# Fused attention and two mixing blocks: value blocks halved on GpSimd, angle weights loaded once and split on GpSimd

**Profiler page.** How to read it: one execution, slowest core, us unless ns; L and a number is a source line. 1 busy time by engine, 2 the same in 40 slices (tenths; PEclk the granted TensorE clock), 3 DMA queues, 4 the chain that set the end, 5 groups by cost and what they waited for, 6 DMA issues and landing times.

```text
span 368.9 us, 6229 instructions
## 1 busy us (share of the span) xinstructions
PE 349.1 (95%) x2496; PEld 307.5 (83%) x2496; DVE 256.2 (69%) x477; ACT 176.4 (48%) x279; POOL 175.9 (48%) x101
## 2 busy tenths in 40 slices
PE   7779879999999999999999999999999999979996
PEld 3667667877799999999988888888888999977885
DVE  3889986899779999998523223325993859996222
ACT  1779998799964335460442325136443523322000
POOL 2475733898869000424529984019200045996000
PEclk9989999999999999999999999999999999999999
DMA  7999959000000000300302226000000300001222
GB/s 254 413 404 407 384 184 356 0 1 2 1 2 0 2 0 0 115 0 2 100 0 59 57 57 258 0 0 2 0 0 2 114 0 2 1 0 59 85 108 93
DMA packets 10685, 32.48 MB, mean 88 GB/s; under 512 B 1312, under 2 KB 2592, under 8 KB 9888
## 3 DMA queue, kind: packets, MB, share of 16 engines
q1 hardware_dynamic: 10656, 32.07, 23.6%
HBM read 28.92 MB, written 3.15 MB: 87 GB/s over the span
## 4 chain that ended last, share of the span: by engine, by line
PE 58%; DVE 18%; ACT 10%; POOL 5%; issue 5%; DMA 1%; SPq 0%; DVEq 0%; ACTq 0%
PE ps L1329 38%; PE ps L1470 4%; PE ps L1471 3%; PE ps L1472 3%; POOL gl L721 3%; ACT probs L741 2%; DVE resid L1129 2%; DVE probs L1002 2%; DVE y L1118 2%; PE ps L1540 2%; PE ps L1539 2%; PE ps L1538 2%; POOL wol L727 2%; PE ps L1348 2%; DMA vt<-v_t 1%
## 5 line engine op out<-in xcount | busy, mean ns | idle before, releaser
L741 ACT ACTIVATE probs<-probs,negmax 128x120 f32<-128x120 f32 x96 | 30.3, 385 | 10.0 <-DVE negmax L1002 10.0
L1129 DVE TENSOR_TENSOR resid<-resid,ps 128x384 f32<-128x384 f32 (+3 forms) x28 | 25.2, 945 | 6.7 <-PE ps L1472 6.7
L1192 DVE SCALAR_TENSOR_TENSOR resid<-ps,resid 128x512 f32<-128x512 f32 x12 | 8.3, 692 | 24.1 <-PE ps L1329 24.1
L1470 PE MATMUL ps<-w1h,x 128*128 128x384 f32 x72 | 24.1, 335 | 0.6 <-issue 0.6
L1470 PE MATMUL ps<-w0h,zh 128*128 128x384 f32 x72 | 24.2, 337 | 0.4 <-DVE t1l L1135 0.4
L1201 DVE BATCH_NORM_STATS2 stats<-vraw 128x6 f32<-128x512 f32 x12 | 8.3, 694 | 22.6 <-ACT vraw L912 22.6
L1319 DVE TENSOR_TENSOR resid<-resid,ps 128x512 f32<-128x512 f32 x12 | 8.2, 687 | 21.6 <-PE ps L1329 21.6
L677 POOL TENSOR_TENSOR ul<-resid,uh 128x2048 fp32r<-128x2048 f32 x3 | 14.1, 4704 | 16.6 <-ACT uh L883 16.6
L1229 DVE SCALAR_TENSOR_TENSOR acc<-ps,gln,acc 128x384 f32<-128x384 f32 (+1 forms) x28 | 18.6, 721 | 4.5 <-PE ps L1540 4.5
L692 POOL TENSOR_TENSOR g_t3l<-g_t,g_wh 128x1152 fp32r<-128x1152 f32 x1 | 2.7, 2692 | 39.2 <-ACT g_wh L896 39.2
L1329 PE MATMUL ps<-gh,woh 128*128 128x512 f32 x48 | 18.8, 391 | 2.8 <-POOL gl L721 2.8
(11 more groups left out here) (212 smaller groups left out, 1174.6 us busy)
## 6 DMA issues: line engine op xcount, KB each, us to landing
vs<-v_win SPq DMA_DIRECT2D x8, 780.0 KB, 8.5
kt<-k_t SPq DMA_DIRECT2D x8, 400.0 KB, 7.0
qs<-q_t SPq DMA_DIRECT2D x8, 384.0 KB, 5.7
vt<-v_t SPq DMA_DIRECT2D x8, 384.0 KB, 6.7
out<-resid SPq DMA_DIRECT2D x12, 256.0 KB, 2.0
t<-w_tokr SPq DMA_DIRECT2D x2, 1152.0 KB, 8.2
raw_in<-w_in SPq DMA_DIRECT2D x8, 256.0 KB, 2.7
g_t<-w_sg SPq DMA_DIRECT2D x3, 576.0 KB, 7.1
```

What stands on the lines that cost most here:

```text
L741: last = act.activation(p, p, ACT.Exp, bias=negmax[s][:, j:j + 1], scale=-1.0)
L1129: dve.tensor_tensor(into, into, ps[:, TOK_BANKS[q][n], 0:CH].unsqueeze(1).broadcast_to([P, len(range(first, end, step)), CH]), ALU.add).th ...
L1192: dve.scalar_tensor_tensor(out=wide_tile(resid, k, c), in0=bank_b(k)[:, 0:WIDE], scalar=0.0, in1=wide_tile(resid, k, c), op0=ALU.max, op1= ...
L1470: pe.matmul(dst, zh_q[:, z], wh_q[:, w], start=j == 0, stop=False)
```

**Old kernel.**

- median of 3 runs: 371.6 us (370.37 to 372.12)
- profiled execution, its own time: 370.88 us
- its span: 368.9 us
- PE / DVE / ACT / POOL busy, share of the span: 95% / 69% / 48% / 48%
- 40 to 45 us: PE, DVE, ACT, POOL busy of 5.00 us: 4.23, 4.93, 4.82, 2.88
- same stretch, share of the DMA engines, GB/s: 1.02, 403
- 60 to 70 us: PE busy of 10.00 us: 10.00
- granted clock of TensorE, 20 to 25, 25 to 30, 30 to 35 us: 0.95, 0.71, 1.00
- first matmul of the angle products: at 59.41 us

**Reference program.**

```python
def _attn_ref(q, k, v):
    block, window = (32, 16)
    nb = S // block                                            # 24 blocks
    k_sum = k.reshape(B, H, nb, block, D).max(axis=3)
    v_sum = v.reshape(B, H, nb, block, D).mean(axis=3)
    scores_l = scale * np.matmul(q, k.transpose(0, 1, 3, 2))   # kept where |i - j| < window
    scores_s = scale * np.einsum('bhsd,bhnd->bhsn', q, k_sum) + np.log(block)
    scores_all = np.concatenate([scores_l_m, scores_s], axis=-1)
    a = softmax(scores_all)
    return np.matmul(a, np.concatenate([v, v_sum], axis=2))

def _moe_ref(x, w_theta, w_tok_r, w_tok_i, w_ch):
    theta = x @ w_theta                                        # the "angle" product, 1536x512 by 512x512
    zr, zi = x * np.cos(theta), x * np.sin(theta)
    u = x + w_tok_r @ zr + w_tok_i @ zi                        # per batch, over tokens
    return u + np.maximum(u @ w_ch, 0.0)
# a third block follows: gelu, layer norm, gating over tokens, w_out
```

**Modification.** For pairs 2 to 7 GpSimd adds the two halves of each block of 32 values (768 columns to 384) into a new tile `vhalf`, and VectorE's reduction reads these 384 columns. In GpSimd's program this stands between the copy of the key windows and the spreading of the key maxima; the next load of the values waits for it, from pair 4's on. The eight loads of w_theta become one of 1 MB, issued behind all loads of the attention; ScalarE's rounding of it is gone, and GpSimd rounds and splits it in four parts of 512 columns, two at the end of each of its last two pair steps. SyncE's loads of the token weights no longer have the w_theta loads, and the wait for a free staging tile, in front of them.

```diff
--- before.py
+++ after.py
@@ -78,8 +78,7 @@
 TOK_BANKS = (BANKS_A, BANKS_B, BANKS_A, BANKS_B, BANKS_A, BANKS_B, BANKS_A)
 TOK_INTO = ((0, 4, 1), (0, 1, 1), (2, 3, 1), (1, 4, 1), (1, 4, 2), (1, 2, 1), (2, 4, 1))
 N_TOK = len(TOK_INTO)
-W_ATT = KD * DM // 8
-JOBS_ATT, JOBS_IN = 8, 8
+JOBS_ATT, JOBS_IN = 4, 8
 J_IN = JOBS_ATT
 J_SG = J_IN + JOBS_IN
 
@@ -168,6 +167,8 @@
         den = at("den", 173952, QTILES)
         rden = at("rden", 174016, QTILES)
         kmax = [at(f"kmax{s}", 174080 + 96 * s, NBLK) for s in range(2)]
+        vhalf = [at(f"vhalf{s}", 174272 + 1536 * s, S // 2) for s in range(2)]
+        wtw = at("wtw", 69632, KD * DM)
         kt = [at(f"kt{s}", 196608 + 3200 * s, KPAD) for s in range(2)]
 
         wch = at("wch", 36864, KD * DM, F32R)
@@ -237,7 +238,9 @@
         kmax_found = sem("kmax_found")
         kmax_done = sem("kmax_done")
         windows_done = sem("windows_done")
+        vhalf_made = sem("vhalf_made")
         vsum_made = sem("vsum_made")
+        w_att_in = sem("w_att_in")
         vmean_done = sem("vmean_done")
         scores_done = sem("scores_done")
         masked_done = sem("masked_done")
@@ -379,7 +382,7 @@
         def pieces(stage, n):
 
             if stage == "att":
-                return [(wth, wtl, n * W_ATT, W_ATT, 0)]
+                return [(wth, wtl, n * DM, DM, n * DM)]
             hi, low = {"in_u": (wuh, wul), "in_v": (wvh, wvl)}[stage]
             return [(hi, low, n * DM, DM, 0)]
 
@@ -387,7 +390,7 @@
 
         def staged(stage, s):
 
-            return raw_in[s] if stage in ("in_u", "in_v") else raw[s]
+            return wtw if stage == "att" else raw_in[s] if stage in ("in_u", "in_v") else raw[s]
 
         def z_part(t, h):
             return t[:, h * Z_HALF:(h + 1) * Z_HALF]
@@ -496,7 +499,6 @@
             sp.wait_ge(vsum_made, 1)
             load_vt((2, 0, 1))
             load_v(1)
-            load_w(w_att, 0, 0, 0, W_ATT)
 
             def step(pair, more, more2):
                 i, s, _ = pair
@@ -505,7 +507,10 @@
                     sp.wait_ge(kmax_done, i + 2)
                     sp.wait_ge(windows_done, i + 2)
                     load_k((i + 3, 1 - s, None))
-                    sp.wait_ge(vsum_made, i + 2)
+                    if i < 1:
+                        sp.wait_ge(vsum_made, i + 2)
+                    else:
+                        sp.wait_ge(vhalf_made, i)
                     load_vt((i + 3, 1 - s, None))
                 if more2:
                     if i >= 2:
@@ -514,15 +519,15 @@
                 if more3:
                     sp.wait_ge(scores_done, i * 2 + 4)
                     load_q((i + 3, 1 - s, None))
-                if more:
-                    load_w(w_att, i + 1, i + 1, 1 - s, W_ATT)
 
             over_pairs(sp, step)
+            load(wtw[:, :], w_att, 0, w_att_in)
 
             load(t2[:, :], w_tokr, 0, wr0_in)
             load(t3[:, :], w_tokr, 1, wr1_in)
 
             sp.wait_ge(windows_done, PAIRS)
+            sp.wait_ge(kmax_done, PAIRS)
             load(wi1[:, :], w_toki, 1, wi1_in)
             sp.wait_ge(w_lo, JOBS_ATT)
             load(t4[:, :], w_toki, 0, wi0_in)
@@ -596,6 +601,21 @@
                                  vmean[s][0:NBLK, :].unsqueeze(1).broadcast_to([NBLK, QTILES, 2 * DV])
                                  ).then_inc(vmean_spread, 1)
 
+            def angle_w(n):
+
+                pool.wait_ge(w_att_in, 16)
+                pool.tensor_copy(rows(wth, n, DM), rows(wtw, n, DM)).then_inc(angle_w_hi, 1)
+
+            def halve_values(pair):
+
+                i, s, m = pair
+                pool.wait_ge(vt_in[s], m * 16 + 16)
+                if i >= 4:
+                    pool.wait_ge(vsum_made, i - 1)
+                v = vt[s][:, :].rearrange("p (n two w) -> p n two w", two=2, w=BLOCK // 2)
+                pool.tensor_tensor(vhalf[s][:, :].rearrange("p (n w) -> p n w", w=BLOCK // 2),
+                                   v[:, :, 0, :], v[:, :, 1, :], ALU.add).then_inc(vhalf_made, 1)
+
             for s in range(2):
                 pool.memset(vmean[s][:, :], 1.0).then_inc(const_set, 1)
             pool.memset(consts[:, 0:1], float(np.float32(np.pi / 2))).then_inc(const_set, 1)
@@ -610,10 +630,14 @@
                 i, s, m = pair
                 if more2:
                     windows((i + 2, s, m + 1))
+                    halve_values((i + 2, s, m + 1))
                     spread_key_max((i + 2, s, m + 1))
                 if more:
                     spread_vmean(after(pair))
-                lo("att", i, i, s)
+                if i >= PAIRS - 2:
+                    for n in range(2 * (i - PAIRS + 2), 2 * (i - PAIRS + 2) + 2):
+                        angle_w(n)
+                        lo("att", n, n, s)
 
             over_pairs(pool, pair_step)
 
@@ -756,13 +780,6 @@
                 act.activation(by_k(resid[:, :])[:, :, ds(t * P, P)], by_k(ps[:, s, :]), ACT.Copy
                                ).then_inc(resid_done, 1)
 
-            def hi(stage, n, job, s, m):
-
-                act.wait_ge(w_loaded[s], m * 16 + 16)
-                for high, _, first, cols, at_raw in pieces(stage, n):
-                    last = act.activation(high[:, ds(first, cols)], raw[s][:, at_raw:at_raw + cols], ACT.Copy)
-                last.then_inc(angle_w_hi, 1)
-
             act.preload_act_table(ACT.Exp)
             exps((0, 0, 0), 0, 0)
             exps((0, 0, 0), 0, 1)
@@ -780,7 +797,6 @@
                 evacuate_turned(pair, 1)
                 if more:
                     exps(after(pair), 0, 1)
-                hi("att", i, i, pair[1], pair[2])
 
             over_pairs(act, pair_step)
             x_turned(0, 0)
@@ -809,6 +825,7 @@
                     act.activation(rows(zh, n - 3, DM), rows(zr, n - 3, DM), ACT.Copy).then_inc(zrh_done, 1)
                 if n == 0:
                     act.wait_ge(wr0_in, 16)
+                    act.wait_ge(w_lo, JOBS_ATT)
                     for h in range(2):
                         tok_w(w0h, t2, h)
                 if 9 <= n < 13:
@@ -874,7 +891,7 @@
             act.activation(wch[:, :], wcw[:, :], ACT.Copy).then_inc(ch_hi, 1)
             def in_hi(n):
 
-                act.wait_ge(w_loaded[n % 2], (J_IN + n) // 2 * 16 + 16)
+                act.wait_ge(w_loaded[n % 2], n // 2 * 16 + 16)
                 act.activation(rows(wvh if n < KD else wuh, n % KD, DM), raw_in[n % 2][:, :], ACT.Copy
                                ).then_inc(in_w_hi, 1)
 
@@ -987,10 +1004,14 @@
             def sum_values(pair):
 
                 i, s, m = pair
-                dve.wait_ge(vt_in[s], m * 16 + 16)
-                if i >= 2:
+                if i < 2:
+                    dve.wait_ge(vt_in[s], m * 16 + 16)
+                    parts, width = vt[s], BLOCK
+                else:
+                    dve.wait_ge(vhalf_made, i - 1)
                     dve.wait_ge(scores_done, i * 2 - 2)
-                dve.tensor_reduce(vsum[s][:, :], vt[s][:, :].rearrange("p (n w) -> p n w", w=BLOCK),
+                    parts, width = vhalf[s], BLOCK // 2
+                dve.tensor_reduce(vsum[s][:, :], parts[:, :].rearrange("p (n w) -> p n w", w=width),
                                   AX.X, ALU.add).then_inc(vsum_made, 1)
 
             def masked(pair, h):
@@ -1617,7 +1638,7 @@
         "k_t": k_t,
         "v_win": v_win,
         "v_t": channels_first(v),
-        "w_att": weight_pieces(moe_w_theta, KD, JOBS_ATT),
+        "w_att": weight_pieces(moe_w_theta, KD, 1),
         "w_tokr": np.concatenate([weight_pieces(r_halves[n], TPB, 1) for n in range(2)], axis=0),
         "w_toki": np.concatenate([weight_pieces(i_halves[n], TPB, 1) for n in range(2)], axis=0),
         "w_ch": weight_pieces(moe_w_ch, KD, 1),
```

**Estimate beforehand.** VectorE, with almost no idle time, was taken to bound the steady pairs, transfers and ScalarE the part ahead of 35 us; -1.2, -0.6 and 0.2 us less waiting sum to -2.0 us: 369.6 us, range 368.2 to 371.3.

**Effect.** The edit saved 0.59% of the run time.

The changed kernel took 369.57 us in the median of 20 runs (366.97 to 373.19), the kernel before 371.68 us (370.15 to 374.93) in as many. The ratio is 0.9941, with a 95% interval of 0.9917 to 0.9965. In a second set of runs (10 against 13), on another chip than that of the experiments with an edit, it was 370.33 us against 371.7 us, ratio 0.9975 (0.9945 to 1.0006), so the gain there was 1.4 us, and its interval does not leave out that there is none. The ratios and intervals are taken over fast runs and not from the two medians, so they can lie 0.1 or 0.2% beside the ratio of the medians. The profiled execution of the changed kernel, 367.16 us with a span of 365.4 us, was one of its three fastest; that of before was 370.88 us. So the two traces set side by side show more (3.5 us) than the medians do (2.1 us).

A forecast was written before the change was run, and what follows sets the result against it.

The forecast's parts named there:

- Step 1: Value reductions on VectorE, steady pairs: halved columns take about 0.40 us off each; three stand on the chain, -1.2 us.
- Step 2: Ahead of 35 us, transfers and ScalarE limit: a 128 KB load less per pair and no ScalarE rounding, counted -0.6 us.
- Step 3: Start of the angle products: 0.2 us of waiting for the last weight piece goes.
- Step 4: GpSimd's four roundings and subtractions at the attention's end: 7.6 us, ending near 57 us; TensorE wants them about 57.4.
- The feared slower rounding: GpSimd's end queue: if a rounding copy costs as much as a subtraction, the queue ends near 59.8 us.
- the slower outcome I named: GpSimd's queue ends near 59.8 us, angle products start later than before, time about 372.2 us; chance of slower 0.06.
- Step 5: Behind the start of the angle products TensorE is full, so the shift of -2.0 us should reach the end.

**Why the prediction was right, and where its steps were not.**

The predicted time was 369.6 us, 2.0 us less than before; measured were 369.57 us against 371.68 us, ratio 0.9941 (0.9917 to 0.9965). The total was right, partly by luck: two of its terms were wrong, one too small by 0.8 us and one too large by 0.6, and made up for each other. In a second set of runs the gain was 1.4 us (370.33 against 371.7 us, ratio 0.9975, 0.9945 to 1.0006); 370.33 us lies within the predicted range of 368.2 to 371.3 us too.

**The main cause.** VectorE limits the steady pairs of the attention: it was busy 4.93 of 5.00 us from 40 to 45 us before and is so after. Its reduction over blocks of values went from 942 to 540 ns, and the turn of the pipeline (from one pair's value reduction to the next pair's) from 5.73 to 5.33 us, 0.40 us less, all of it passed on. Each kernel was traced twice. From the start of pair 3's value reduction to the first angle product the kernel took 36.05 and 35.84 us before and 33.65 and 33.61 us after. Five reductions lie on that stretch: 2.0 us. With the weights loaded once and split on GpSimd but no half sums the turn stayed at 5.73 us; with the half sums but the old weights it was 5.33 us; and with a reduction of 384 columns and no work added to GpSimd (half of the values left out) it was 5.33 us too, so GpSimd's additions of 1009 ns each cost nothing there. The times of these three kernels, 371.07, 370.55 and 370.77 us against 371.78 us, do not price the parts well: only for the last does the interval of the ratio (0.9937 to 0.9991) leave out that there is no gain. What each part is worth is read from the traces.

**Step 1, three reductions of 0.40 us on the path: right in size, wrong in number.** I estimated 0.54 us for 384 columns; 0.54 us was measured. I counted three reductions, -1.2 us, because the chain that ended last ran over only three in the one trace I had. At pairs 3 and 4 it ran over ScalarE and TensorE there, in a trace with half clock from 24 to 28 us, but VectorE, 4.78 of 5.00 us busy from 20 to 25 us and 4.81 from 25 to 30 us, was nearly full as well. In a second trace of the same kernel, with a granted clock of 1.00 there, the chain ran over all five. After the change the turn from pair 3 to pair 4 was 5.34 us like the others. The term should have been five times 0.40, 2.0 us.

**Step 2, 0.6 us ahead of 35 us from the weight pieces that leave transfers and ScalarE: missed.** With the weights moved alone, the way from the first value reduction to pair 3's took 15.95 us, against 15.70 and 15.80 us before, and the following turns 5.73 us. What ended that stretch was the landing of pair 3's keys, and a 128 KB load less per pair did not bring them earlier there. No gain shows from the 1.09 us that ScalarE no longer waited.

**Step 3, 0.2 us at the start of the angle products: right.** From the last value reduction to the first angle product it took 12.90 and 12.91 us before and 12.63 us with the weights moved alone. In both traces of before TensorE waited 0.20 us there for GpSimd's last weight piece.

**Step 4, GpSimd's roundings and subtractions at the end would be close to what TensorE waits for: right.** Forecast were 7.6 us of work (four times 0.55 and four times 1.30 us are 7.4), ending near 57 us where TensorE wanted it at 57.4. It was 7.7 us, from 48.19 to 55.87 us, with the first angle product at 55.92 us in one trace, and to 55.88 us with the product at 56.52 us in the other. In neither does the profile show TensorE waiting for it. The feared slower rounding did not come: 607 ns for 512 columns, where I had estimated 0.55 us. With one more copy per part, 2.2 us more in all, TensorE waited 1.19 us for the queue, in a trace in which it had also stopped for 2.44 us, and the median was 371.07 us. So the slower outcome I named needed more than these 2.2 us: they took back 0.7 to 1.5 us of the gain.

The Trainium skill, page "GPSIMD Engine Reference", section "Elementwise — side-by-side cycle accounting", gives 4497 ns for an addition of 2048 float32 columns on GpSimd, by my estimate from it 2.2 ns per column, and about half of that on VectorE. The trace agrees on GpSimd: 1272 ns for a subtraction of 512 columns and 1009 ns for an addition of 384 are 2.1 ns per further column. So GpSimd spends 1009 ns to save VectorE 402 ns, and that pays only because GpSimd had the room.

**Step 5, the shift reaches the end: right.** From the first angle product to the end of the span it took 309.49 us before and 309.48 us after, where the clock did not fall. In the second traces, where it fell to 0.91 from 324 to 344 us in both, it took 311.10 and 310.78 us.

**What the medians add.** In the first traces the changed kernel's span is 3.5 us shorter, the median time only 2.1 us. Of the 30 runs of the changed kernel whose mean clock is known, 16 had 0.986 and 4 had 0.995 or more; of 48 runs of the kernel before, 12 and 13. At a mean clock of 0.986 the medians are 369.81 and 371.85 us, 2.0 us apart. The two at 1.000 of the changed kernel took 366.97 and 367.16 us. The runs are from several chips, so this is a comparison in the rough.

**What stays open.** From the first value reduction to pair 3's, the changed kernel took 14.78 and 15.28 us, the kernel before 15.70 and 15.80 us. Neither part of the change alone shortened it, though counted from the start of the span pair 3's reduction came 0.2 to 1.1 us earlier in all five traces with the shorter reduction. Two traces of each, with falls of the clock in some, do not settle whether the change is the cause. Nor was it tried what makes the changed kernel run more often at a lower mean clock, or why it gained only 1.4 us in the second set.

**What to carry to other kernels.**

Where an engine is nearly 100% busy in every turn of a pipeline, what is taken off it counts in all turns, also in those where the chain of waits of one trace happens to run over another engine: count by the busy share of the limiting engine, not by the pieces of one chain (here the chain of one trace ran over three reductions and that of the next over five). Do not count a load or an operation taken off engines that wait for something else until it is shown on the path. When work is moved to an idle engine, look for the place where it piles up; here it was the last 8 us ahead of the angle products, with 0.05 and 0.64 us to spare in the two traces.

**What the runs showed of the hardware.**

In three of the eight traces TensorE stopped once inside a group of 24 score matmuls, always ahead of the group's last two, in the group that starts 3.4 us behind pair 6's value reduction. The profile shows no engine or data transfer that it waited for: 2.09 us with the half sums alone, 2.44 us with the extra copies, 0.43 us with the shorter reduction and nothing added to GpSimd. The transfers show one packet of instructions of 16 KB (0.33 MB in 20 packets) ahead of each stop, while the 16 DMA engines were full of data (share 1.0):

| kernel | packet at us | TensorE comes to the two matmuls | goes on at |
|---|---|---|---|
| half sums alone | 42.8 to 43.0 | 43.35 | 45.44 |
| extra copies | 42.8 to 43.0 | 42.77 | 45.21 |
| shorter reduction | 41.6 to 41.8 | 43.84 | 44.27 |
| before | 41.6 to 41.8 | 45.2 | no stop |
| changed | 39.2 to 39.4 | 42.5 | no stop |

TensorE goes on 2.2 to 2.7 us after the packet, and where it gets there later than that (3.1 us or more after the packet, in the other three traces too) it does not stop. I infer, and did not test, that it waited for its instructions; the profile does not say whose instructions a packet holds. If so, a kernel that gets there earlier is exposed where its packet does not come earlier too, and part of the gain can go this way. The changed kernel gets there 2.7 us earlier than the one before, with a packet 2.4 us earlier. The Trainium skill, page "Runtime: NRT & Kernel Launch", section "Instruction fetch mechanics", says that the sequencer fetches blocks of 16 KiB over its own DMA queue while the current block runs, and that crossing a block's end is mostly hidden. The size agrees with these packets; if the inference holds, the crossing was not hidden in these three traces.

A stop of 2 us cost more than itself: with the half sums alone the granted clock fell to 0.50 (1.2 GHz) from about 45 to past 51 us, and the way from the last value reduction to the first angle product grew by 4.3 us for a stop of 2.09 us. With the extra copies it was 0.50 to 0.74 from 46 to 50 us behind a stop of 2.44 us; behind the stop of 0.43 us it stayed at 1.00.
